# Score placing of the first two units moved from ScalarE to VectorE, with a new order of the first two turns

### Which function is being tuned?

```python
for t in range(S):                                   # attention
    cur = einsum('bhd,bhe->bhde', u[None] * kt, vt)
    y[:, :, t] = einsum('bhd,bhde->bhe', rt, state + cur)
    state = wt[:, :, :, None] * state + einsum('bhd,bhe->bhde', kt, vt)
...
h = x @ w_in                                         # first MLP, 384 -> 1024 -> 384
solu = h * softmax(h)
ln = (solu - mean(solu)) / sqrt(var(solu) + 1e-06) * g_ln
x = ln @ w_out
...
h = x @ w_in                                         # second MLP, 384 -> 2048 -> 384
g = relu(h) ** 2
return g @ w_out
```

### Which lines change?

Three of the first four pairs of `place` and `take_level5` (unit 0's second half, unit 1's both halves) are done by VectorE with `tensor_copy` in place of ScalarE's activation with Copy. The lists of turns 0 and 1 are given a new order on SyncE (the loads), VectorE, ScalarE and GpSimd; TensorE's lists and all later turns stay.

```diff
+BY_VECTOR = ((0, 1), (1, 0), (1, 1))
 SP_AT = [
-    {"load_w": 2, "load_odd": 5, "load_k": 3, "repack": 6, "load_r": 0, "load_v": 7, "load": {5: 1, 6: 4, 7: 8, 8: 9}},
-    {"load_w": 1, "load_odd": 4, "load_k": 0, "repack": 3, "load_r": 7, "load_v": 8, "keep": {8: 5}, "load": {9: 2, 10: 6}},
+    {"load_w": 3, "load_odd": 6, "load_k": 0, "repack": 4, "load_r": 1, "load_v": 9, "load": {5: 2, 6: 5, 7: 7, 8: 8}},
+    {"load_w": 3, "load_odd": 2, "load_k": 4, "repack": 6, "load_r": 1, "load_v": 8, "keep": {8: 7}, "load": {9: 0, 10: 5}},
...
 DVE_AT = [
-    {"bonus": (0, 3), "carry": ((1, 5), (4, 7), (6, 10), (11, 15), (16, 18), (23, 33)), "w_products": 2, "scores": ((9, 13), (12, 19), (14, 21),
-     (17, 22), (20, 24)), "output": 30, "state": 32, "x_low": 34, "piece": {0: 25, 1: 26, 2: 27, 3: 28, 4: 29, 5: 31}, "masks": 8},
-    {"bonus": (1, 0), "carry": ((3, 2), (6, 5), (10, 8), (16, 11), (20, 24), (34, 33)), "w_products": 4, "scores": ((13, 14), (15, 17), (21, 22),
-     (26, 25), (27, 30)), "output": 37, "state": 42, "x_low": 40, "max": (12, 18), "gate": (19, 28), "variance": (23, 31), "normalise": (29, 32),
-     "ln_low": (35, 36), "y_low": 41, "piece": {6: 7, 7: 9, 8: 38, 9: 39}},
+    {"bonus": (0, 2), "carry": ((1, 4), (7, 8), (10, 11), (14, 16), (18, 21), (5, 6)), "w_products": 3, "scores": ((12, 17), (13, 19), (15, 20),
+     (22, 23), (24, 26)), "output": 32, "state": 34, "x_low": 36, "piece": {0: 25, 1: 29, 2: 30, 3: 31, 4: 33, 5: 35}, "masks": 9, "place_1": 27,
+     "level5_1": 28},
+    {"bonus": (1, 0), "carry": ((3, 2), (5, 6), (8, 9), (14, 16), (18, 22), (37, 38)), "w_products": 4, "scores": ((11, 10), (13, 12), (21, 24),
+     (23, 29), (28, 31)), "output": 42, "state": 46, "x_low": 43, "max": (15, 19), "gate": (20, 26), "variance": (25, 32), "normalise": (27, 36),
+     "ln_low": (39, 40), "y_low": 45, "piece": {6: 7, 7: 17, 8: 41, 9: 44}, "place_0": 30, "place_1": 33, "level5_0": 34, "level5_1": 35},
...
 ACT_AT = [
-    {"repack": 28, "side": ((0, 2), (7, 11), (14, 18)), "right": ((1, 6), (5, 9), (10, 12), (13, 15), (16, 17)), "place": (19, 21), "level5": (20,
-     22), "k_natural": 24, "output": 27, "x_high": 29, "piece": {0: 3, 1: 4, 2: 8, 3: 23, 4: 25, 5: 26}},
-    {"repack": 32, "side": ((0, 1), (12, 13), (15, 22)), "right": ((3, 4), (7, 6), (9, 8), (14, 10), (18, 19)), "place": (20, 24), "level5": (21,
-     25), "k_natural": 27, "output": 29, "x_high": 34, "exp": (11, 16), "squares": (17, 23), "ln_high": (26, 28), "narrow": (31, 35, 36), "y_high":
-     37, "piece": {6: 2, 7: 5, 8: 30, 9: 33}},
+    {"repack": 27, "side": ((3, 0), (8, 11), (14, 16)), "right": ((1, 5), (6, 7), (9, 10), (12, 13), (15, 17)), "place": (18, 22), "level5": (19,
+     25), "k_natural": 23, "output": 26, "x_high": 29, "piece": {0: 2, 1: 4, 2: 20, 3: 21, 4: 24, 5: 28}},
+    {"repack": 31, "side": ((5, 1), (11, 8), (19, 20)), "right": ((2, 3), (4, 6), (7, 10), (12, 14), (21, 22)), "place": (18, 33), "level5": (25,
+     24), "k_natural": 28, "output": 30, "x_high": 35, "exp": (13, 15), "squares": (16, 23), "ln_high": (26, 29), "narrow": (32, 34, 36), "y_high":
+     37, "piece": {6: 0, 7: 9, 8: 17, 9: 27}},
...
 POOL_AT = [
-    {"carry": ((0, 3), (2, 4), (5, 6), (7, 9), (8, 10), (11, 13)), "masks": 1, "decay": 12, "clear": 14},
-    {"carry": ((0, 1), (4, 2), (5, 3), (6, 7), (8, 9), (13, 12)), "root": (10, 14), "decay": 11, "clear": 15},
+    {"carry": ((0, 2), (3, 6), (5, 7), (8, 10), (9, 11), (13, 12)), "masks": 1, "decay": 4, "clear": 14},
+    {"carry": ((1, 0), (3, 2), (4, 7), (5, 8), (6, 10), (11, 13)), "root": (9, 14), "decay": 12, "clear": 15},
...
+            def place(u, h):
+
+                xs = slice(HX * h, HX * (h + 1))
+                v.wait_ge(level_taken[h], scores_taken(u, IN_BK - 1))
+                for b2 in range(2):
+                    rows = block_rows(2 * b2)
+                    e.tensor_copy(att[rows, xs, :, 0:BK].rearrange("p x i t -> p (x i) t"),
+                                  att[rows, xs, :, BK:T].rearrange("p x i t -> p (x i) t")).then_inc(placed[h], 1)
+
+            def take_level5(u, h):
+
+                v.wait_ge(level_mm[h], level_count(u, LEVELS - 1))
+                v.wait_ge(placed[h], u * 2 + 2)
+                for c in range(NBK):
+                    dst = att[block_rows(c % 2 * 2), HX * h:HX * (h + 1), :, BK:T]\
+                        .rearrange("p (b two) i t -> p b two i t", two=2)[:, :, c // 2]
+                    last = e.tensor_copy(dst, flex[block_rows(c), h, FCOL:FCOL + P].rearrange("p (b i t) -> p b i t", i=2, t=BK))
+                last.then_inc(att_ready[h], 1)
...
+                for h in range(2):
+                    if i == at.get(f"place_{h}"):
+                        place(u, h)
+                    if i == at.get(f"level5_{h}"):
+                        take_level5(u, h)
...
-                    if i == at["place"][h]:
+                    if i == at["place"][h] and (u, h) not in BY_VECTOR:
                         place(u, h)
-                    if i == at["level5"][h]:
+                    if i == at["level5"][h] and (u, h) not in BY_VECTOR:
                         take_level5(u, h)
```

### What did one profiled run look like?

How to read it: one execution, slowest core, us unless ns; L and a number is a source line. 1 busy time by engine, 2 the same in 40 slices (tenths; PEclk the granted TensorE clock), 3 DMA queues, 4 the chain that set the end, 5 groups by cost and what they waited for, 6 DMA issues and landing times.

```text
span 786.9 us, 25069 instructions
## 1 busy us (share of the span) xinstructions
PE 741.9 (94%) x10264; PEld 617.6 (78%) x10264; DVE 504.0 (64%) x1075; ACT 444.3 (56%) x952; POOL 164.4 (21%) x242
## 2 busy tenths in 40 slices
PE   2659989899999999999999999999999999999997
PEld 2548789678988888888888888878888888887886
DVE  6795886868748767546868546868635864623333
ACT  5786785776835757625756724766633673422322
POOL 5342140341303313111313111322101300000000
PEclk9988999999999999999999999999999999999999
DMA  6605718757443744343545342444532433424652
GB/s 177 220 23 189 267 71 291 249 180 252 173 164 108 238 154 150 120 159 109 202 140 183 136 160 102 146 174 151 169 143 87 158 126 128 159 81 152 205 194 90
DMA packets 34017, 125.49 MB, mean 159 GB/s; under 512 B 5104, under 2 KB 10608, under 8 KB 33904
## 3 DMA queue, kind: packets, MB, share of 16 engines
q1 hardware_dynamic: 33264, 123.13, 45.6%
q10 hardware_dynamic: 640, 0.75, 0.3%
HBM read 105.39 MB, written 17.30 MB: 156 GB/s over the span
## 4 chain that ended last, share of the span: by engine, by line
PE 86%; ACT 4%; issue 3%; DVE 3%; DMA 2%; SPq 1%; POOL 0%; DVEq 0%; ACTq 0%; POOLq 0%
PE hid L674 25%; PE acc L691 25%; PE flex L624 12%; PE flex L655 12%; PE flex L552 4%; PE flex L638 3%; PE flex L592 2%; PE flex L579 2%; ACT att L1064 1%; ACT r_right L1064 1%; PE flex L567 1%; PE flex L603 1%; PE flex L527 1%; PE flex L556 1%; DMA r_right<-in_rO 1%
## 5 line engine op out<-in xcount | busy, mean ns | idle before, releaser
L674 PE MATMUL hid<-y_hi,w 128*128 128x512 f32 (+1 forms) x624 | 202.2, 382 | 0.8 <-ACT y_hi L1064 0.5
L691 PE MATMUL acc<-g_hi,w 128*128 128x512 f32 (+1 forms) x624 | 197.4, 377 | 1.6 <-DVE g_lo L936 1.0
L1300 POOL TENSOR_TENSOR k_t<-k_t,w_up 128x256 f32<-128x256 f32 x120 | 91.3, 778 | 224.0 <-PE flex L552 176.6
L674 PEld LDWEIGHTS hid<-y_hi,w 128*128 128x128 f32 x624 | 115.6, 189 | 23.3 <-issue 1.6
L691 PEld LDWEIGHTS acc<-g_hi,w 128*128 128x128 f32 x624 | 114.9, 188 | 23.5 <-issue 1.6
L932 DVE TENSOR_TENSOR act<-act 128x512 f32<-128x512 f32 (+1 forms) x104 | 75.0, 721 | 83.2 <-ACT g_hi L1064 83.0
L1064 ACT ACTIVATE act<-hid 128x512 f32<-128x512 f32 (+1 forms) x104 | 59.0, 567 | 122.1 <-PE hid L674 115.1
L1064 ACT ACTIVATE r_right<-r_t 64x256 f32<-64x256 f32 x240 | 100.6, 419 | 44.9 <-DVE r_t L846 41.7
L674 PE MATMUL hid<-y_lo,w 128*128 128x512 f32 (+1 forms) x312 | 116.7, 374 | 0.0
L691 PE MATMUL acc<-g_lo,w 128*128 128x512 f32 (+1 forms) x312 | 116.5, 373 | 0.0
L936 DVE TENSOR_TENSOR g_lo<-act,g_hi 128x512 fp32r<-128x512 f32 (+1 forms) x104 | 75.4, 725 | 3.6
(11 more groups left out here) (114 smaller groups left out, 1083.6 us busy)
## 6 DMA issues: line engine op xcount, KB each, us to landing
w<-split_w SPq DMA_DIRECT2D x88, 768.0 KB, 4.5
split_w<-w SPq DMA_DIRECT2D x16, 768.0 KB, 5.6
r_t<-in_rT SPq DMA_DIRECT2D x11, 512.0 KB, 5.1
w_t<-in_wT SPq DMA_DIRECT2D x11, 512.0 KB, 6.1
k_t<-in_kT SPq DMA_DIRECT2D x11, 512.0 KB, 5.4
v_n<-in_vN SPq DMA_DIRECT2D x12, 384.0 KB, 4.1
out<-o_stage SPq DMA_DIRECT2D x5, 768.0 KB, 7.6
o_stage<-in_w2in SPq DMA_DIRECT2D x16, 192.0 KB, 3.8
```

What stands on the lines that cost most here:

```text
L674: last = mm(hid[:, cols], w2[:, step % RING, w, k * P:(k + 1) * P], y[:, k, cols], start=n == 0, stop=n == len(terms) - 1)
L691: last = mm(acc[:, d, cols], w2[:, step % RING, w, rows], gx[:, step % 2, cols], start=j == 0 and n == 0, stop=j == final and n == 2, skip ...
L1300: e.tensor_tensor(halves(k_t[K_BUF[l + 1]][:, half(h)], l)[:, :, 0, :], left, right_w, ALU.mult).then_inc(k_ready[h], 1)
```

### How fast was the old version?

| | |
|---|---|
| time, median of 3 runs | 789.54 us (789.45 to 789.89) |
| the profiled execution | 788.64 us, span 786.9 us, mean granted TensorE clock 0.991 |
| TensorE busy | 741.9 us, 94% of the span |
| VectorE busy | 504.0 us, 64% |
| ScalarE busy | 444.3 us, 56% |
| GpSimd busy | 164.4 us, 21% |
| chain that ended last | TensorE 86%, ScalarE 4%, issue 3%, VectorE 3%, DMA 2% |

### Did it help?

Run time stayed within half a per cent, up by 0.44%.

| | before | after |
|---|---|---|
| time, median over all runs | 787.93 us (785.96 to 789.89) | 791.87 us (788.92 to 796.01) |
| ratio, 95% interval | | 1.0044 (1.0029 to 1.0058) |
| profiled execution; span | 788.64 us; 786.9 us | 792.03 us; 790.3 us |
| mean granted TensorE clock | 0.991 | 0.991 |
| start of unit 0's output product | 29.45 us | 29.25 us |

The kernel became slower by 0.44%, about 3.5 us (the two medians lie 3.9 us apart). Of the 3.4 us in the span, 2.40 us are there when unit 1's output starts, so most of the loss arises in turns 0 and 1. It doesn't stay constant behind them: at the output of unit 2 the changed kernel is 1.16 us late (114.15 against 112.99), at that of unit 3 2.77 and at that of unit 11 3.2. The granted clock falls at different times in the two traces: from 80 to 90 us it is 0.83 before and 1.00 after, from 145 to 155 us 1.00 before and 0.83 after.

What follows compares the result with a forecast made beforehand. In the first 120 us the chain from VectorE over ScalarE to the next small product was taken as the bound, afterwards TensorE. Gains of 1.5 + 2 + 0.5, less 0.5 for waits elsewhere, made 3.5 us: 786.0 us, range 782.5 to 789.3.

Steps and rivals of the forecast that it cites:

- The scores of unit 0 are complete 2 to 2.5 us earlier: Turn 0: piece 2 behind the levels gives about 1.3 us, and the second half's copies leave ScalarE; counted with odd-row loss as 1.5.
- About 1 us is lost by the late odd rows: Turn 0: about 1 us of the earlier scores may be lost, as unit 1's odd rows load behind the repacking.
- TensorE's 3.04 us wait for a copy of k goes; VectorE takes 2.6 us more; so 2 us are won: Turn 1: the copy of k comes ahead of the first half's placing on ScalarE; with VectorE nearly full, 2 us counted.
- The wait of 1.25 us for unit 2's product goes: Turn 1: loading r for unit 2 ahead of the repacking may remove this wait; counted as 0.5 us.
- Time won early reaches the end nearly whole: After 120 us TensorE itself sets the pace, so time won before should reach the end nearly whole.
- The strongest way to the other side: Turn 1's carries delayed by VectorE, TensorE's first level held by odd rows: 2 us more idle, 791.5 us; slower 0.11.

### Why was the prediction wrong?

The prediction was 786.0 us, 3.5 us faster than the 789.54 us known then; the kernel became 0.44% slower (interval 0.29 to 0.58%), about 3.5 us, with medians of 787.93 and 791.87 us.

**Main cause: turn 1's new lists, with unit 1's copies on VectorE.** With turn 0 left as it was and only turn 1 changed, the ratio to before was 1.0036 (1.0016 to 1.0057), close to the 1.0044 of the whole change, and unit 1's output started 3.28 us late. In the changed kernel the last product of the score levels starts 0.84 us earlier than before (58.42 against 59.26), yet level 5 is complete at 64.4 us where it was at 62.4. What lies between is VectorE's list: from the second tile's maximum to the end of level 5 it is busy for 12.33 of 12.88 us, where it had 8.65 of 11.45. The second tile's gate and the first tile's normalise now stand ahead of the first half's mask copy of level 4, which runs at 58.58 and not at 56.29 (its product came late too, at 57.56 against 55.57, so the list holds it up by about 0.4 us); behind it come 4.78 us of copies. TensorE's transposes of k wait 2.33 us for them, and unit 1's output starts at 68.20 and not at 65.80. Of the 2 us at level 5, 0.62 are there already at the second maximum and about 1.4 arise in this stretch. Turn 1's list on ScalarE adds a second delay: the first half's copy of k stands behind copies of r, and TensorE waits 2.66 us for it where turn 0 is as before.

**A second loss lies beside it: the late odd rows**, the rows of r for unit 1 that are now loaded behind turn 0's repacking. Four kernels have turn 0's new order and differ in these two things alone (ratio to before, 95% interval):

| | odd rows ahead of the repacking | odd rows behind it |
|---|---|---|
| turn 1 as before | 1.0016 (0.9995 to 1.0036) | 1.0058 (1.0033 to 1.0084) |
| turn 1 as changed | 1.0053 (1.0029 to 1.0076) | 1.0044 (1.0029 to 1.0058), the change |

Putting back either one alone wins nothing that can be told; with both put back no loss can be told either. So the losses don't add up, and each path alone makes the kernel late by about the whole amount. The intervals of the first row overlap slightly, so the step from the odd rows, about 0.4%, is likely and not proven.

Point by point:

- *The scores of unit 0 are complete 2 to 2.5 us earlier.* They were complete 0.1 us earlier (27.33 against 27.42), and unit 0's output started 0.2 us earlier. The wait for weight piece 2 went, but ScalarE waits 1.37 us for GpSimd's k instead, piece 2 now stands beside piece 3 (1.58 us together) ahead of its copies of k, and VectorE needs 2.44 us for the second half's copies, not the 1.3 us that I took from a 1,024-column instruction. ScalarE had needed 1.97.
- *About 1 us is lost by the late odd rows.* TensorE waits 5.88 us for them, and the first MLP, which stands behind that product in the list, starts 4.17 us later. The load is issued at 34.67 and its product starts 4.77 us after that. In the kernel before, with nothing else changed, the same late load was harmless (0.9998, 0.9978 to 1.0018): it held up the first MLP by 2.75 us and not by 4.
- *TensorE's 3.04 us wait for a copy of k goes; VectorE takes 2.6 us more; so 2 us are won.* **This is the step that failed.** The wait did go (0.21 us is left, for a copy of r), and the product behind it started 0.84 us earlier. But I subtracted the extra VectorE work from the gain as if it were spread over the turn. All of it, and 4.78 us instead of 2.6, stood in one queue between level 4 and the transposes of k. Of the excess, 1.2 us are one pair of copies that ran beside GpSimd (1.79 us, the other pair 0.59). In place of 2 us won, unit 1's output started 2.40 us late, turn 0's lateness included.
- *The wait of 1.25 us for unit 2's product goes.* It did, but unit 1's output was by then late by 2.40 us; the product itself came 1.08 us late (82.76 against 81.68).
- *Time won early reaches the end nearly whole.* Not shown, and not so for time lost. In the changed kernel 2.40 us at unit 1's output are 1.16 at unit 2's and 3.2 at unit 11's; with the odd rows loaded early in the changed kernel, 6.37 us late at unit 1's output were 2.45 at unit 11's.
- *The strongest way to the other side* (VectorE's extra work delays the carries, the late odd rows hold TensorE's first level, 791.5 us) comes close to what happened. The odd rows did hold the first level; VectorE's extra work held up not the carries but its own copies and the transposes of k behind them. That 791.5 lies so near the measured 791.87 is partly luck: it counts 2 us from 789.54, and the loss is about 3.5 us from 787.93. I gave "slower" a chance of 0.11, because I set the cost by the length of the added instructions and not by what stood behind them in each list.

A page of the Trainium skill, Perfetto Trace Analysis, section Optimizing Scalar/DVE Operations, says that where VectorE is saturated, moving work from it to ScalarE may make sense. This case bears that out only in part: the change moved work onto a VectorE that was then busy for 12.33 of 12.88 us and lost time, but moving unit 1's copies back to ScalarE, in the new order, won nothing either (1.0083).

What stays open: how much of turn 1's loss is the copies and how much the order. The old order with all the copies on VectorE took 793.55 us (1.0069, 1.0042 to 1.0097), but there ScalarE also waits 6.10 us for the repacked x (3.18 before), and TensorE 4.15 us for the odd rows. The new order with all of them on ScalarE took 793.66 us (1.0056, 1.0035 to 1.0078), but with unit 0's output 1.94 us late. The new order with unit 1's copies alone on ScalarE took 794.19 us (1.0083, 1.005 to 1.0115), with the second sum of squares behind them. None of the three moves one thing only. GpSimd's new list of turn 1 isn't the cause by itself: with the old one the ratio was 1.0041 (1.0018 to 1.0063). The granted clock doesn't differ over the whole between the two traces, 0.991 in both; with turn 1 alone changed its mean over the runs was 0.989 against 0.9925, and what that costs wasn't separated.

### What carries over to other kernels?

Where each engine works through a static list, price a moved step by what stands behind it in the new list up to the next engine that waits, and look at how full that engine is in just those microseconds (12.33 of 12.88 us here), not at its share of the span (64%). The longest new wait in a trace isn't the cause until its removal has been run: here taking away 5.88 us of waiting uncovered a wait of 2.43 us for another engine and won nothing. When a change alters two stages, run each stage alone first; that showed two parallel losses where undoing one of them could not. And lateness at one point of a single trace isn't yet lateness at the end: 6.37 us there became 2.45 here.

### What did the runs show of the hardware?

A copy of 32 x 256 on VectorE had no fixed price. Its tile's rows in the changed kernel (shortest, median and longest ns) show 271 to 1,453 ns, while the level 5 copies from PSUM keep to 279 to 296 ns:

```profile
L830 DVE COPY att<-flex x12: 279/285/296, 26.1 to 64.1; 32x128 f32<-32x128 f32 x12
L820 DVE COPY att<-att x6: 271/452/1453, 24.8 to 61.7; 32x256 f32<-32x256 f32 x6
```

The longest is in the pair at 58.97 (1.79 us); GpSimd's product of the state ran from 59.10 to 60.62:

```profile
59.10 1.52 POOL L1332 TENSOR_TENSOR state<-state,w_up 128x768 f32<-128x768 f32 x1
```

Its second copy started at 59.31, took 1.45 us and ended 0.14 us after that product. With turn 1 alone changed the same pair took 1.80 us beside the same 1.52 us product (59.91), and the next pair 0.59. With GpSimd's old list of turn 1 the product ran ahead of the pair, which then took 1.24 us beside two carries of k (60.42, 1.24 us), as unit 0's pair did in the changed kernel (1.25 us beside 1.24 us at 24.65):

```profile
58.05 1.47 POOL L1332 TENSOR_TENSOR state<-state,w_up 128x768 f32<-128x768 f32 x1
...
60.58 1.24 DVE L820 COPY att<-att 32x256 f32<-32x256 f32 x2
```

So a pair took 0.59 or 0.60 us where GpSimd had no large instruction beside it, and 0.94 to 2.04 over all the runs where it had. ScalarE took about 0.85. The Trainium skill, SBUF — State Buffer, section Who interferes with whom, says that a VectorE copy in a two-port mode and GpSimd compete for a shared pair of ports, and that whichever issues first holds it for its whole instruction while the other blocks. The traces agree: the copy that met the product lasted 1.45 us, the quickest 0.27. Which mode the copies ran in no row shows. And a level 5 copy, 285 ns on VectorE in the median, is no quicker than on ScalarE (268 ns).

Single executions of the kernel before reached from 784.3 to 793.0 us over all the runs, so a difference of 1 or 2 us between two traces decides nothing by itself.
